# Attention turns written out in one fixed order per engine, running sums split in two calls, and ln|a| from ln re and the squared quotient

## The edit

From chunk 1 on ln|a| is computed as ln re + 0.5 ln(1 + (im/re)^2), in place of 0.5 ln(re^2 + im^2). The two squares, their sum and the largest |im| give way to a squared quotient that also returns its largest value, and to one fused multiply-add; the halving and the cap join the subtraction of the correction. For chunk 0 the sum of squares stays and returns its largest value. `cumulate` is two calls, each with a semaphore of its own, so that `decays` waits for the sum of ln|a| alone. The first sums wait for 4 of GpSimd's constants where the old ones waited for 15. The loop from turn 20 on is gone: all 48 turns are written out on every engine, with the order of the first 20 turns changed as well, and SyncE's loads are written out in another order. The diff is cut to the new functions and the head of each list.

```diff
+        POOL_TRIANGLES = 4
...
                 if m > 1:
                     sp.wait_ge(c_ratio, m)
                     sp.wait_ge(c_L, m)
-                    sp.wait_ge(c_high, m)
                 for b in range(half * B // 2, (half + 1) * B // 2):
...
             load_a(0, 0, (0,))
             load_a(0, 1)
+            load_qk(0, 1)
+            load_a(1, 1)
+            load_qk(0, 3)
+            load_a(1, 0)
+            load_qk(1, 3)
+            load_router()
             load_qk(0, 0)
-            load_a(1, 0)
-            load_a(1, 1)
-            load_qk(0, 1)
+            load_v(0)
+            load_v(1)
             load_qk(0, 2)
             keep_turns(0, 0)
-            load_qk(0, 3)
-            load_v(0)
             load_qk(1, 0)
-            load_a(2, 0)
+            load_qk(1, 1)
             load_a(2, 1)
             keep_turns(0, 1)
+            load_a(2, 0)
             spread_decay(0)
-            sp.wait_ge(s_pc, POOL_REC)
-            for half in range(2):
-                sp.dma_start(mix[half * HALF:half * HALF + D, :, D2:MIX],
-                             moe_w_gate.rearrange("(j f d) e -> f d j e", f=2, d=D)[half]).then_inc(c_mix, 16)
-            for b in range(1, B):
...
-            def highest_im(k):
-                m, bs = PIECES[k]
-                a_loaded(dve, k)
-                nc.vector.tensor_reduce(guard[:, 1, k:k + 1], aas[m % 2][:, 1, bs], AX.XY, ALU.max,
-                                        apply_absolute_value=True).then_inc(c_high, 1)
-
...
-                nc.vector.tensor_tensor(la[:, m % 3, bs], la[:, m % 3, bs], im2_of(k), ALU.add).then_inc(c_m2, 1)
+                nc.vector.tensor_tensor_reduce(la[:, m % 3, bs], la[:, m % 3, bs], im2_of(k), 1.0, 0.0, ALU.add, ALU.max,
+                                               guard[:, 1, k:k + 1]).then_inc(c_m2, 1)
 
             def ratio(k):
                 m, bs = PIECES[k]
                 dve.wait_ge(c_rcp, k + 1)
                 nc.vector.tensor_tensor(lb[:, m % 3, bs], aas[m % 2][:, 1, bs], lb[:, m % 3, bs], ALU.mult).then_inc(c_ratio, 1)
+
+            def square_ratio(k):
+                m, bs = PIECES[k]
+                dve.wait_ge(c_ratio, k + 1)
+                dve.wait_ge(c_low, k + 1)
+                nc.vector.tensor_tensor_reduce(lc_of(k), lb[:, m % 3, bs], lb[:, m % 3, bs], 1.0, 0.0, ALU.mult, ALU.max,
+                                               guard[:, 1, k:k + 1]).then_inc(c_r2, 1)
+
+            def ln_mag(k):
+                m, bs = PIECES[k]
+                dve.wait_ge(c_ln, k + 1)
+                nc.vector.scalar_tensor_tensor(la[:, m % 3, bs], lc_of(k), 0.5, la[:, m % 3, bs], ALU.mult, ALU.add
+                                               ).then_inc(c_lm, 1)
+
+            def capped_ln_a(k):
+                m, bs = PIECES[k]
+                dve.wait_ge(c_corr, k + 1)
+                nc.vector.scalar_tensor_tensor(la[:, m % 3, bs], la[:, m % 3, bs], LN_CAP, lc_of(k), ALU.min, ALU.subtract
+                                               ).then_inc(c_L, 1)
 
...
-            nc.vector.memset(psum[:, 6, :], 0.0).then_inc(c_y0, 1)
+            lowest_re(0)
             square_re(0)
             mag2(0)
-            lowest_re(0)
-            highest_im(0)
             ratio(0)
             ln_a(0)
-            highest_im(1)
+            lowest_re(1)
             square_re(1)
-            lowest_re(1)
             mag2(1)
             fraction(0)
             ratio(1)
             fraction(1)
+            ratio(2)
             lowest_re(2)
+            square_ratio(2)
             ln_a(1)
-            ratio(2)
             rotate(0)
-            square_re(2)
+            rotate(1)
+            ln_mag(2)
             fraction(2)
-            rotate(1)
-            mag2(2)
-            highest_im(2)
             fraction(3)
+            nc.vector.memset(psum[:, 6, :], 0.0).then_inc(c_y0, 1)
             mask(0)
-            lowest_re(3)
             mask(1)
+            capped_ln_a(2)
+            add_kv(0)
             add_carry(1)
             rotate(2)
...
-            for u in range(TURN_0, UNITS + 3):
-                m, at = divmod(u, 2 * B)
-                done = (u - 4) // 2
-                prepared = m + 3 if m >= 1 and m + 2 < NCH else 0
-                if u % 2 == 0 and 0 <= done < NT - B:
-                    add_kv(done)
-                if u % 2 and (u + 1) // 2 < NT:
-                    rotate((u + 1) // 2)
...
-                nc.scalar.activation(lb[:, m % 3, bs], aas[m % 2][:, 0, bs], ACT.Ln).then_inc(c_lnre, 1)
-
-            def square_re(k):
-                m, bs = PIECES[k]
-                nc.scalar.activation(la[:, m % 3, bs], aas[m % 2][:, 0, bs], ACT.Square).then_inc(c_re2, 1)
+                ln_to = lb if k < 2 else la
+                nc.scalar.activation(ln_to[:, m % 3, bs], aas[m % 2][:, 0, bs], ACT.Ln).then_inc(c_lnre, 1)
 
             def square_im(k):
                 m, bs = PIECES[k]
                 a_loaded(act_e, k)
-                if k >= 2:
-                    act_e.wait_ge(c_low, k + 1)
-                    act_e.wait_ge(c_lnre, k + 1)
-                    act_e.wait_ge(c_re2, k + 1)
                 nc.scalar.activation(im2_of(k), aas[m % 2][:, 1, bs], ACT.Square).then_inc(c_sq, 1)
 
             def inverse_re(k):
                 m, bs = PIECES[k]
                 act_e.wait_ge(c_lnre, k + 1)
-                nc.scalar.activation(lb[:, m % 3, bs], lb[:, m % 3, bs], ACT.Exp, scale=-1.0).then_inc(c_rcp, 1)
+                ln_at = lb if k < 2 else la
+                nc.scalar.activation(lb[:, m % 3, bs], ln_at[:, m % 3, bs], ACT.Exp, scale=-1.0).then_inc(c_rcp, 1)
 
             def ln_mag2(k):
                 m, bs = PIECES[k]
                 act_e.wait_ge(c_m2, k + 1)
                 nc.scalar.activation(la[:, m % 3, bs], la[:, m % 3, bs], ACT.Ln).then_inc(c_ln, 1)
 
+            def ln_ratio(k):
+                act_e.wait_ge(c_r2, k - 1)
+                nc.scalar.activation(lc_of(k), lc_of(k), ACT.Ln, bias=1.0).then_inc(c_ln, 1)
+
             def inverse_mag(k):
                 m, bs = PIECES[k]
-                act_e.wait_ge(c_low, k + 1)
-                act_e.wait_ge(c_ln, k + 1)
-                nc.scalar.activation(lc_of(k), la[:, m % 3, bs], ACT.Exp, scale=-0.5).then_inc(c_inv, 1)
+                if k < 2:
+                    act_e.wait_ge(c_low, k + 1)
+                    act_e.wait_ge(c_lnre, k + 1)
+                    act_e.wait_ge(c_ln, k + 1)
+                else:
...
-                act_e.wait_ge(c_lt, n + 1)
+                act_e.wait_ge(c_Lt, n + 1)
...
+                act_e.wait_ge(c_Lt, B * m + (half + 1) * B // 2)
...
+            ln_re(0)
             square_im(0)
-            ln_re(0)
+            inverse_re(0)
+            square_im(1)
             ln_mag2(0)
-            inverse_re(0)
             inverse_mag(0)
             correction(0)
+            ln_re(1)
             trig_tables()
             angle(0)
             ln_exp_tables()
-            ln_re(1)
-            square_im(1)
+            inverse_re(1)
             decays(0)
-            inverse_re(1)
+            ln_re(2)
             ln_mag2(1)
+            inverse_re(2)
             inverse_mag(1)
+            decays(1)
             correction(1)
-            decays(1)
-            ln_re(2)
-            inverse_re(2)
             trig_tables()
-            act_e.wait_ge(s_pc, POOL_REC)
             trig(0, 0)
             angle(1)
             angle(2)
             ln_exp_tables()
+            ln_ratio(2)
             decays(2)
             evacuate(0)
-            square_im(2)
+            inverse_mag(2)
+            evacuate(1)
+            correction(2)
+            evacuate(2)
+            trig_tables()
...
-            def cumulate(n, routed):
+            def cumulate_ln(n, routed):
                 m, b = divmod(n, B)
-                k = piece_of(n)
-                pe.wait_ge(c_L, k + 1)
+                if n == 0:
+                    pe.wait_ge(s_pc, POOL_TRIANGLES)
+                pe.wait_ge(c_L, piece_of(n) + 1)
+                after(pe, c_ex, n)
+                after(pe, c_rlc, routed)
+                nc.tensor.matmul(psum[:, 0, 0:DM], causal[:], la[:, m % 3, b], start=True, stop=True).then_inc(c_Lt, 1)
+
+            def cumulate_angle(n):
+                m, b = divmod(n, B)
+                if n == 0:
+                    pe.wait_ge(s_pc, POOL_TRIANGLES)
                 if m == 0:
-                    pe.wait_ge(c_th, k + 1)
+                    pe.wait_ge(c_th, piece_of(n) + 1)
                 else:
                     pe.wait_ge(c_car, m)
-                after(pe, c_ex, n)
-                after(pe, c_rlc, routed)
-                nc.tensor.matmul(psum[:, 0, 0:DM], causal[:], la[:, m % 3, b], start=True, stop=True)
                 after(pe, c_fr, n)
                 nc.tensor.matmul(psum[:, 1, 0:DM], cum_t[:], lb[:, m % 3, b], start=True, stop=True).then_inc(c_lt, 1)
 
...
 
             def transpose(u):
```

(347 more changed lines are left out.)

599 lines of the change are left out of this document (292 added, 307 removed).

## The computation

```python
# q, k, v, a_re, a_im: (4, 8, 768, 48)
mag = np.sqrt(a_re * a_re + a_im * a_im)
scale = np.minimum(mag, 0.999) / (mag + 1e-06)
a_re_n, a_im_n = (a_re * scale, a_im * scale)
for t in range(S):
    ar, ai = (a_re_n[:, :, t, :, None], a_im_n[:, :, t, :, None])
    new_re = ar * S_re - ai * S_im
    new_im = ar * S_im + ai * S_re
    kv = np.einsum('bhd,bhe->bhde', k[:, :, t], v[:, :, t])
    S_re, S_im = (new_re + kv, new_im)
    y[:, :, t] = np.einsum('bhd,bhde->bhe', q[:, :, t], S_re)
# x = y as (3072, 384)
# expert layer: e = argmax(x @ w_gate + bias[modality]); out = gate * (relu(x @ w1[e]) @ w2[e]), 8 experts, F = 1024
# dense layer: (silu(x @ w_gate) * (x @ w_val)) @ w_out, d_ff = 1536
```

## The kernel as it stood

| what | value |
|---|---|
| median of 3 runs | 978.32 us (977.26 to 978.86) |
| the profiled execution's own time | 980.54 us |
| span of its trace | 978.8 us |
| TensorE matmul busy | 923.5 us (94%) |
| VectorE busy | 559.8 us (57%) |
| ScalarE busy | 373.0 us (38%) |
| GpSimd busy | 183.2 us (19%) |

### Its profile

The page is one execution under the profiler, slowest core; times in us unless marked ns, Lnnn a source line. Parts: engine busy times, 40 slices in busy tenths (PEclk is TensorE's granted clock), DMA queues, the critical chain, the costliest instruction groups (busy, mean ns, idle before and its releaser), DMA issues.

```text
span 978.8 us, 15363 instructions
## 1 busy us (share of the span) xinstructions
PE 923.5 (94%) x6014; PEld 881.4 (90%) x6014; DVE 559.8 (57%) x960; ACT 373.0 (38%) x536; POOL 183.2 (19%) x207
## 2 busy tenths in 40 slices
PE   2799999999879999999999999999999999999996
PEld 0677978888769999999999999999999999999995
DVE  7998787755565666666644545444454544445442
ACT  7997998846443444444431111111111111111111
POOL 7246353533752111100000010100101010010101
PEclk9999999999979999999999999999999999999999
DMA  5554432120378977666601010100001010000000
GB/s 194 144 164 163 93 90 81 19 59 17 115 238 298 313 243 253 223 197 194 187 29 33 8 41 1 49 1 25 25 10 40 1 49 1 25 25 1 25 1 24
DMA packets 68661, 90.56 MB, mean 93 GB/s; under 512 B 26575, under 2 KB 55519, under 8 KB 68580
## 3 DMA queue, kind: packets, MB, share of 16 engines
q1 hardware_dynamic: 57444, 62.91, 21.4%
q0 software_dynamic: 4288, 14.18, 4.1%
q10 hardware_dynamic: 6848, 12.39, 3.7%
HBM read 69.72 MB, written 19.72 MB: 91 GB/s over the span
## 4 chain that ended last, share of the span: by engine, by line
PE 85%; ACT 6%; issue 3%; DVE 2%; POOL 2%; DMA 2%; SPq 0%; POOLq 0%; ACTq 0%; DVEq 0%
PE psum L2076 30%; PE psum L2088 15%; PE psum L2027 10%; PE psum L2040 10%; PE psum L1777 4%; PE psum L1786 4%; PE psum L1822 2%; PE psum L1767 2%; PE psum L1803 2%; PE psum L1825 2%; PE psum L1756 1%; PE psum L1758 1%; ACT L1375 1%; ACT arena L1453 1%; PE psum L1997 1%
## 5 line engine op out<-in xcount | busy, mean ns | idle before, releaser
L2076 PE MATMUL psum<-xT_parts,w_parts 128*128 128x384 f32 x1728 | 318.5, 337 | 1.8 <-issue 1.8
L2076 PEld LDWEIGHTS psum<-xT_parts,w_parts 128*128 128x128 f32 x1728 | 303.9, 188 | 2.1 <-issue 2.1
L1357 DVE TENSOR_TENSOR group_work<-group_work,psum 128x384 f32<-128x384 f32 x96 | 53.3, 555 | 235.0 <-ACT group_work L1734 235.0
L1734 ACT ACTIVATE group_work<-psum 128x384 f32<-128x384 f32 x96 | 47.1, 491 | 364.3 <-PE psum L2076 359.7
L2088 PE MATMUL psum<-w_parts,act_parts 128*128 128x384 f32 x864 | 168.0, 338 | 1.3 <-DVE act_parts L1364 1.2
L2088 PEld LDWEIGHTS psum<-w_parts,act_parts 128*128 128x128 f32 x864 | 152.4, 188 | 4.0 <-DVE act_parts L1364 4.0
L635 POOL DMA_INDIRECT out<-group_work,sorted_id x24 | 23.4, 976 | 535.6 <-ACT group_work L1741 530.7
L2027 PE MATMUL psum<-xT_parts,expert_parts 128*128 128x400 f32 x576 | 117.2, 348 | 1.9 <-DVE expert_parts L1299 1.6
L2040 PE MATMUL psum<-act_parts,expert_parts 128*128 128x400 f32 x576 | 114.8, 343 | 0.0
L2027 PEld LDWEIGHTS psum<-xT_parts,expert_parts 128*128 128x128 f32 x576 | 103.6, 188 | 2.4 <-DVE expert_parts L1299 1.7
L2040 PEld LDWEIGHTS psum<-act_parts,expert_parts 128*128 128x128 f32 x576 | 104.8, 188 | 0.2
(11 more groups left out here) (201 smaller groups left out, 1055.1 us busy)
## 6 DMA issues: line engine op xcount, KB each, us to landing
group_work<-in_w_pieces SPq DMA_DIRECT2D x64, 384.0 KB, 4.0
yT_scratch<-group_work ACTq DMA_DIRECT2D x8, 600.0 KB, 6.3
arena<-in_q_rows SPq DMA_DIRECT2D x24, 192.0 KB, 3.8
arena<-in_k_rows SPq DMA_DIRECT2D x24, 192.0 KB, 4.3
arena<-in_v_rows SPq DMA_DIRECT2D x24, 192.0 KB, 3.6
x_scratch<-x_all SPq DMA_DIRECT2D x24, 192.0 KB, 1.9
group_work<-yT_scratch SPq DMA_DIRECT2D x8, 576.0 KB, 3.8
xs_scratch<-group_work POOLq DMA_DIRECT2D x7, 576.0 KB, 5.4
```

The lines of the kernel that those rows point to most:

```text
L1357: link(nc.vector.tensor_tensor(sig[:, w % 2, :], sig[:, w % 2, :], psum[:, w % 2, 0:GW], ALU.mult))
L2076: last = nc.tensor.matmul(psum[:, b, 0:GW], wt[:, i, k, f * P:(f + 1) * P], x_p[:, j, g % 2, k, 0:GW], start=(k == n == 0), stop=(k == KC ...
```

## On the chip

Faster: a run takes 1.2% less time than it did.

| what | before | after |
|---|---|---|
| median, same chip | 978.42 us (977.26 to 978.86) | 965.94 us (964.99 to 967.39) |
| ratio to before, 95% interval | 1 | 0.9876 (0.9858 to 0.9893) |
| profiled execution; span of its trace | 980.54 us; 978.8 us | 967.39 us; 965.7 us |
| TensorE matmul busy | 923.5 us | 919.9 us |
| first sum behind the attention (`cum_part`) starts | 269.50 us | 256.61 us |

The account below looks back on a forecast made before the run. It took full VectorE and ScalarE to bound 25 to 75 us, TensorE the late attention. About 5 us, 2 to 3 and perhaps 1, less some lost to late loads, net 7 to 8: 971 us, 962 to 979 for 8 in 10.

Parts of the forecast that it names:

- about 5 us, because less work on two full engines shortens the path: Attention, 25 to 75 us: work saved on full VectorE and ScalarE, which alternate on the path, carries over by about 5 us.
- the first part: Attention before turn 20: about 5 us from saved work, plus 2 to 3 us from denser order and less slow clock.
- The amount of saved work: Before 75 us: some 6 us less work on VectorE and 4 to 5 us less on ScalarE.
- a denser order and less slow clock before turn 20 add 2 to 3 us: Early attention: instructions packed closer and a clock slowed less add 2 to 3 us to the saved work's gain.
- perhaps 1 us from the written-out order behind turn 20: Attention after turn 20: writing out the order gains perhaps 1 us, as TensorE has little idle time left there.
- TensorE is full: Late attention: TensorE busy 25.00 of 25 us from 225 to 250 us, so other engines' work is worth nothing there.
- slower, near 983 us, if q and k of block 0 come late in the new order of loads: Kernel start: reordered loads delay the first rotation by 8 us, giving about 983 us; slower by over 0.2% had chance 0.13.
- splitting the sums takes away a part of TensorE's wait for the angle: Before block 2's sums: part of TensorE's 7.83 us wait goes, only if rotated q and k of blocks 0 and 1 come sooner.

## Afterwards

### Why the prediction held in its range and went wrong in its terms

**The main cause.** All five lists of instructions were rewritten together with the arithmetic, and so far as was tried the gain of 12.5 us needs both. The new arithmetic in the order of before took 996.70 us, and 989.32 us with four instructions moved; the arithmetic of before in the new order took 985.96 us. All three are slower than the kernel before (978.4 to 978.8 us). What the fitted lists took away is mostly time in which TensorE stood still: up to the end of the attention it is busy 228.2 of 256.6 us where it was busy 232.05 of 269.5, so 9.0 of the 12.9 us are idle time that went and 3.9 us are matmuls that took less. The order of the loads is a part of it: with the loads alone as before the kernel took 973.81 us. And a saved pass is worth what its place makes of it. Leaving out the search for the largest |im| brought nothing in the old lists (979.18 us against 978.78, ratio 1.0002, 0.9988 to 1.0015), while the same search put back into the new lists cost 6.6 us (972.51 us against 965.94). How the 12.5 us divide between order and saved work stays open, since no order was fitted to the old arithmetic.

**Forecast: about 5 us, because less work on two full engines shortens the path.** This step failed: less work did not by itself shorten the path, and that the size for the first part came near is luck. It read "busy 24.27 of 25 us" as "the path". Both engines were full, but what TensorE waited for was the place of single instructions: the first mask, started at 40.35 us behind a search of 1.74 us and other passes, with TensorE 2.55 us idle for it. With the searches taken out of the old order that mask came at 39.30 us, and TensorE's next transposes still started at 42.31 us (42.30 before), because they waited for an evacuation that stood behind a table load on ScalarE. In the new lists a pass of VectorE does lengthen the path, by 6.6 us for the 10.6 us of searches. The amount of saved work was estimated about right (6 us and 4 to 5 us): in the first 75 us VectorE's busy time fell by 4.4 us and ScalarE's by 4.6, though more turns were done in them.

**Forecast: a denser order and less slow clock before turn 20 add 2 to 3 us.** The size of the whole first part, 7 to 8 us, was close: the lead was 6.4 us at the 1000th matmul, near turn 20. But no run gives the order a part of its own there, and the clock brought nothing: from 25 to 75 us it was granted at 0.89 and 0.86 where it had been 0.93 and 0.90.

**Forecast: perhaps 1 us from the written-out order behind turn 20.** This was the term that was mis-sized: by the count of matmuls the lead grew from 6.4 us at the 1000th to 11.9 at the 2150th, so this part brought 5.5 us, and it is why 965.94 came out under the 971 that was forecast. It is the order that brings it: with the new arithmetic everywhere and the order of before in the first 20 turns, the new order behind them gained 5 us on the kernel before, and the fixed pattern 0.3 us at most. "TensorE is full" was read from the one stretch of 225 to 250 us (25.00 of 25). From 125 to 150 and from 175 to 225 us it had 23.46, 23.51 and 23.17 of 25, and its step for the rows waited 5.9 us over the attention for ScalarE's copy of yT, 3.9 of them from 130 to 232 us. Three of the six waits are of 1.16 us, and in each the copy stood behind a table load of 1.28 us and two sine passes. The wait for the copy is 0.2 us in all now. The Trainium skill, in "ScalarE: Activation LUTs", section "What ACT_TABLE_LOAD costs", gives 1283 ns for the load and some 1380 ns of drain with it. The 1283 ns agree with the trace (1.28 us); the drain doesn't show here, as the load began 0.03 us behind the end of the evacuation ahead of it (180.38 and 180.41 us) and the first sine 0.01 us behind the load.

**Forecast: slower, near 983 us, if q and k of block 0 come late in the new order of loads.** This did not happen. The queue was not at its limit: in the first 25 us it moved 298 GB/s where it had moved 196, and the first rotation began at 27.30 us against 27.51. Nor does the 983 us come out of the forecast's own terms: a rotation 8 us late on 971 us gives 979 us. The order of loads in fact mattered the other way. With the loads alone in the order of before, the kernel took 973.81 us, 7.9 us more, and TensorE waited 5.35 us in it for the router's columns, issued at 46.92 us and not at 12.99. The rest was not taken apart; the granted clock from 50 to 75 us was 0.76 there and not 0.86.

**Forecast: splitting the sums takes away a part of TensorE's wait for the angle.** That wait, ahead of block 2, went from 7.83 to 6.52 us. The share of the split by itself was not tried.

**How the order and the arithmetic hang together.** The new chain for ln|a| goes back and forth between ScalarE and VectorE more often (ln re, inverse, quotient, square, ln, multiply-add, inverse, ln, subtract). Put into the places of the old one it made the kernel 18 us slower (996.70 us). One wait of 5.66 us of ScalarE for a multiply-add, with an evacuation queued behind, stopped TensorE for 5.69 us; moving four such multiply-adds ahead took 7.4 us off (989.32 us). What makes up the other 10.5 us, 10.2 of them lost in the first 150 us, was not taken apart. The old arithmetic in the new order took 985.96 us, with a wait of 13.63 us at the start. And the new order cut off at turn 20, with the old fixed pattern behind, took 981.74 us, and the old order up to turn 20 with the new one behind 987.92 us. Such halves are no prices for a half of the change: each one holds misplacements that neither whole kernel has.

### What to carry to other kernels

When several engines are nearly full and feed each other turn by turn, don't add up saved passes: look for the instruction that the bounding engine waits for, and ask what stands ahead of it in its own engine's list. In this kernel a saved pass was worth something only in lists that were fitted again, with the loads fitted too. To price a saving, add or take away one pass that no other engine waits for, in both orders and in comparable places, rather than splice two orders: three searches of 3.6 us in all ahead of the first rotations held them up by 2.5 us in the new lists, and in the old lists, where the longest of the three stood behind them, they cost nothing. Before calling an engine full, look at all stretches: the four from 125 to 225 us, at 23.2 to 24.3 of 25 us busy, held 5.6 us of idle time, about what the order behind turn 20 brought.

### What the runs showed of the hardware

The largest value came almost free with the pass that made the numbers. The groups of the squared quotient with its largest value, and of the plain product over the same 128x1536, in the changed kernel:

```profile
L928 DVE CUSTOM_DVE_ANT_0 x_all<-arena 128x1536 f32<-128x1536 f32 x3 | 5.4, 1801 | 0.2
...
L922 DVE TENSOR_TENSOR arena<-x_all,arena 128x1536 f32<-128x1536 f32 x3 | 5.2, 1742 | 0.0
...
L928 DVE CUSTOM_DVE_ANT_0 arena<-arena 128x1536 f32<-128x1536 f32 x2 | 3.5, 1758 | 0.1
```

The search as a pass of its own took 1741 ns in the kernel before; as a by-product it took 16 to 59 ns and a read of 0.08 us.

The same instructions took longer on average in the denser schedule: VectorE's rotations (128x768, 48 of them) 1067 ns where they had taken 1003, and GpSimd's scaling of the state (20 of them) 1290 ns where it had taken 1007. Their medians stayed (950 ns in both kernels; 829 and 830 ns), so it is some of them that took much longer, up to 1801 and 2737 ns. No run here tells why.
